# Attention transposes and attended rows on 64-row halves of TensorE's array, side by side in two PSUM banks

### Which function is being tuned?

```python
scores = scale * q @ k.T + slopes[h] * -(pos_q - pos_k)   # 0 <= pos_q - pos_k < 128, else -1e9
attn = exp(scores - max) / (sum + 1e-9)
x = (attn @ v) as [2304, 512]
logits = x @ w_gate + modality_bias[modality_id]
e = argmax(logits); gate = softmax(logits)[e]
x = gate * (relu(x @ w1[e]) @ w2[e])
out = ((x @ m_w1) * (x @ m_w2)) @ m_w3 @ m_wout
```

### What was edited?

A transpose of 128 rows becomes two transposes of 64 rows each, on the upper and the lower half of the array, which write 64 columns each into two PSUM banks. q and k are loaded in tiles of 128 rows, as v is, instead of 96 rows. The attended rows of the two heads are formed by two 64-row products of 72 columns, in two banks, in place of one 128-row product of 144 columns. The transposed probabilities then fill banks 2 and 3, which leaves three banks for the scores: they rotate over 0, 1 and 5. The copies of k's transposes go from VectorE to ScalarE, those of probability tiles 0, 1 and 3 from ScalarE to VectorE and of tile 2 the other way; the orders of TensorE, VectorE and ScalarE change with that. Normalising the attended rows is one VectorE instruction instead of three, and so is keeping their logits.

```diff
+        banks = [ctx.enter_context(nc.psum_tensor(f"bank{2 * j}and{2 * j + 1}", [P, 1024], F32))[:] for j in range(4)]
+        bank = [banks[j // 2][:, j % 2 * 512:j % 2 * 512 + 512] for j in range(8)]
...
-        def score_bank(i, j, h):
-            return (bank[0], bank[1], bank[3], bank[5])[(i + j) % 2 * 2 + h]
+        def score_bank(i, h):
+            return bank[((0, 1), (5, 0), (1, 5), (0, 1), (5, 0))[i][h]]
+        def two_banks(n):
+            return banks[n].rearrange("p (g c) -> p g c", g=2)
...
-            if i in (0, 1, 3):
-                return probT_by_act, p * 3 + (1, 2, 0, 3)[i]
-            return probT_by_dve, p * 2 + i // 2
+            if i == 2:
+                return probT_by_act, p + 1
+            return probT_by_dve, p * 4 + (1, 2, 0, 3, 4)[i]
...
+            def load_head(dst, src, landed):
+                sp.dma_start(dst[:, 0:QT - 1, :],
+                             src[:, 0:(QT - 1) * P, :].rearrange("o (i p) d -> p (o i) d", p=P)).then_inc(landed, 16)
+                sp.dma_start(dst[0:TAIL, QT - 1, :],
+                             src[:, (QT - 1) * P:S, :].rearrange("o p d -> p (o d)")).then_inc(landed, 16)
             def load_qk(p, j):
-                for h in range(2):
-                    for raw, src in ((q_raw[j], q_heads), (k_raw[j], k_heads)):
-                        sp.dma_start(raw[:, :, h, :],
-                                     src[ds(p * 2 + h, 1), :, :, :].rearrange("o p r d -> (o p) r d")).then_inc(qk_ld[j], 16)
+                for raw, src in ((q_raw[j], q_heads), (k_raw[j], k_heads)):
+                    for h in range(2):
+                        load_head(raw[:, :, h, :], src[ds(p * 2 + h, 1), :, :], qk_ld[j])
...
             def evac_probT(p, i):
                 act.wait_ge(probT_psum, p * QT + i + 1)
-                if i == 0:
-                    act.activation(probT[:, :, 0:P], bank[2].rearrange("p (h c) -> p h c", h=2)[:, :, 0:P],
-                                   ACT.Copy).then_inc(probT_by_act, 1)
-                else:
-                    act.activation(probT[:, :, i * 2 * P - P:i * 2 * P + P], bank[2].rearrange("p (h c) -> p h c", h=2),
-                                   ACT.Copy).then_inc(probT_by_act, 1)
+                act.activation(probT[:, i].rearrange("p h n (g t) -> p (h n) g t", g=2),
+                               two_banks(1)[:, :, 0:2 * P].rearrange("p g (b t) -> p b g t", t=HALF), ACT.Copy).then_inc(probT_by_act, 1)
+            def evac_columns(dst, n):
+                act.activation(dst[:, 0:(QT - 1) * P].rearrange("c (i g t) -> c g i t", g=2, t=HALF),
+                               two_banks(n)[:, :, 0:(QT - 1) * HALF].rearrange("c g (i t) -> c g i t", t=HALF), ACT.Copy)
+                return act.activation(dst[:, (QT - 1) * P:S], bank[2 * n][:, (QT - 1) * HALF:QT * HALF], ACT.Copy)
             def evac_qT(p, j):
                 act.wait_ge(qT_psum, p + 1)
-                dst = qT[j][:, 0:S].rearrange("c (p r) -> c r p", r=RPP)
-                for n in range(2):
-                    ins = act.activation(dst[:, n * 3:n * 3 + 3, :], bank[6 + n][:, 0:288].rearrange("c (r p) -> c r p", r=3), ACT.Copy)
-                ins.then_inc(qT_ready, 1)
+                evac_columns(qT[j], 3).then_inc(qT_ready, 1)
+            def evac_kT(p, j, n):
+                act.wait_ge(kT_psum, p + 1)
+                evac_columns(kT[j], n).then_inc(kT_ready, 1)
             def evac_oT(p):
@@ -573,25 +584,23 @@
                                    bias=neg_max[0:rows, u:u + 1], accum_out=rowsum[j][0:rows, i, h, :]).then_inc(prob_ready, 1)
             def pair(p, half, j, col, is_first, is_last):
-                if not is_first:
-                    exp_tile(p - 1, 1 - j, 4)
-                    evac_probT(p - 1, 3)
                 exp_tile(p, j, 0)
                 if not is_last:
                     evac_qT(p + 1, 1 - j)
                 exp_tile(p, j, 1)
-                evac_probT(p, 0)
+                if not is_last:
+                    evac_kT(p + 1, 1 - j, 3)
                 exp_tile(p, j, 2)
-                evac_probT(p, 1)
                 if not is_first:
                     evac_oT(p - 1)
+                evac_probT(p, 2)
                 exp_tile(p, j, 3)
+                exp_tile(p, j, 4)
             evac_qT(0, 0)
-            act.wait_ge(pads_set, 4)
+            evac_kT(0, 0, 0)
+            act.wait_ge(pads_set, 7)
             all_pairs(act, pair)
-            exp_tile(PAIRS - 1, 1, 4)
-            evac_probT(PAIRS - 1, 3)
             evac_oT(PAIRS - 1)
...
             def evac_probT(p, i):
                 dve.wait_ge(probT_psum, p * QT + i + 1)
-                src = bank[2].rearrange("p (h c) -> p h c", h=2)
+                if i == 0:
+                    dst, src = probT[:, 0, :, 1, :].rearrange("p b (g t) -> p b g t", g=2), two_banks(1)[:, :, 0:P]
+                elif i < QT - 1:
+                    dst, src = probT[:, i].rearrange("p h n (g t) -> p (h n) g t", g=2), two_banks(1)[:, :, 0:2 * P]
+                else:
+                    dst, src = probT[:, i, :, :, 0:HALF].rearrange("p h n t -> p (h n) t"), bank[2][:, 0:4 * HALF]
                 if i < QT - 1:
-                    parts = [(P, i * 2 * P - P, 0, 2 * P)]
+                    ins = dve.tensor_copy(dst, src.rearrange("p g (b t) -> p b g t", t=HALF))
                 else:
-                    parts = [(P, i * 2 * P - P, 0, TAIL), (TAIL, i * 2 * P, P, TAIL)]
-                for keys, to, of, n in parts:
-                    ins = dve.tensor_copy(probT[0:keys, :, to:to + n], src[0:keys, :, of:of + n])
+                    ins = dve.tensor_copy(dst, src.rearrange("p (b t) -> p b t", t=HALF))
                 ins.then_inc(probT_by_dve, 1)
...
+            def head_rows(lo, hi):
+                return two_banks(3)[:, :, 0:QT * OW].rearrange("p h (i w) -> p h i w", w=OW)[:, :, :, lo:hi]
...
+                dve.tensor_tensor(xo[j].rearrange("p i (h d) -> p h i d", h=2), head_rows(0, D),
+                                  rinv[j].rearrange("p i h o -> p h i o").broadcast_to([P, 2, QT, D]), ALU.mult).then_inc(normed, 1)
...
+                dve.tensor_tensor(lg_heads.rearrange("p i h e -> p h i e"), head_rows(D, OW),
+                                  rinv[j].rearrange("p i h o -> p h i o").broadcast_to([P, 2, QT, E]), ALU.mult).then_inc(lg_step, 1)
...
             def pair(p, half, j, col, is_first, is_last):
                 biased_scores(p, j, 0, is_first)
                 if not is_first:
+                    evac_probT(p - 1, 3)
+                biased_scores(p, j, 1, is_first)
+                if not is_first:
                     evac_probT(p - 1, 4)
-                biased_scores(p, j, 1, is_first)
                 biased_scores(p, j, 2, is_first)
-                if not is_last:
-                    evac_kT(p + 1, 1 - j, 6)
+                evac_probT(p, 0)
+                evac_probT(p, 1)
                 biased_scores(p, j, 3, is_first)
                 biased_scores(p, j, 4, is_first)
-                evac_probT(p, 2)
                 if not is_first:
                     attended_rows(p - 1, 1 - j)
...
+            def half_transposes(dst, src, halves):
+                for g in range(halves):
+                    rows = slice(g * HALF, (g + 1) * HALF)
+                    ins = pe.transpose(dst[g], src[rows], ident[rows, rows])
+                return ins
             def transpose_rows(raw, first_bank, done):
-                for n in range(RPP):
-                    ins = pe.transpose(bank[first_bank + n // 3][:, (n % 3) * 96:(n % 3 + 1) * 96],
-                                       raw[:, n, :, :].rearrange("p h d -> p (h d)"), ident[0:96, 0:96])
+                for i in range(QT):
+                    to = slice(i * HALF, (i + 1) * HALF)
+                    ins = half_transposes([bank[first_bank + g][:, to] for g in range(2)],
+                                          raw[:, i, :, :].rearrange("p h d -> p (h d)"), 2 if i < QT - 1 else 1)
                 ins.then_inc(done, 1)
             def scores(p, j, i):
                 _, _, rows, k0, nk, _ = unit(2 * i)
-                need(pe, neg_ready, (p * QT + i - 1) * 2)
+                if i == 0:
+                    need(pe, neg_ready, p * UNITS)
+                else:
+                    pe.wait_ge(neg_ready, p * UNITS + i * 2 - 1)
                 for h in range(2):
                     heads = slice(h * D, (h + 1) * D)
-                    ins = pe.matmul(score_bank(i, j, h)[:, 0:nk], qT[j][heads, i * P:(i + 1) * P], kT[j][heads, k0:k0 + nk],
+                    ins = pe.matmul(score_bank(i, h)[:, 0:nk], qT[j][heads, i * P:(i + 1) * P], kT[j][heads, k0:k0 + nk],
                                     start=True, stop=True)
                 ins.then_inc(s_psum, 1)
...
+                blocks = 2 if i else 1
                 for h in range(2):
-                    u = i * 2 + h
-                    _, _, rows, k0, nk, _ = unit(u)
```

(132 more changed lines are left out.)

### What did one profiled run look like?

How to read it: one execution, slowest core, us unless ns; L and a number is a source line. 1 busy time by engine, 2 the same in 40 slices (tenths; PEclk the granted TensorE clock), 3 DMA queues, 4 the chain that set the end, 5 groups by cost and what they waited for, 6 DMA issues and landing times.

```text
span 797.4 us, 14306 instructions
## 1 busy us (share of the span) xinstructions
PE 770.3 (97%) x4344; PEld 632.2 (79%) x4345; DVE 315.6 (40%) x911; ACT 222.5 (28%) x587; POOL 176.7 (22%) x194
## 2 busy tenths in 40 slices
PE   5999999999999999999999978999999999999996
PEld 4677777665457888888888868989999899998994
DVE  4677777776207544554455441121111211112111
ACT  3888878852331200000001103211211122121120
POOL 6011111116602510000002605222212222222221
PEclk9999999999999999999999998999999999999999
DMA  5443344807834420000001423010010100200001
GB/s 113 86 96 90 90 92 92 272 28 244 273 132 159 164 88 26 13 26 26 13 26 39 165 88 94 1 67 13 6 75 1 67 13 0 79 0 26 14 1 39
DMA packets 79142, 58.57 MB, mean 73 GB/s; under 512 B 64384, under 2 KB 64384, under 8 KB 79104
## 3 DMA queue, kind: packets, MB, share of 16 engines
q1 hardware_dynamic: 70848, 33.91, 15.8%
q10 hardware_dynamic: 5344, 14.68, 5.6%
q0 software_dynamic: 2912, 9.48, 3.1%
HBM read 42.55 MB, written 11.57 MB: 68 GB/s over the span
## 4 chain that ended last, share of the span: by engine, by line
PE 94%; DVE 2%; issue 1%; ACT 1%; DMA 0%; SPq 0%; DVEq 0%; POOL 0%; POOLq 0%; ACTq 0%
PE bank L1109 13%; PE bank L1111 13%; PE bank L1110 13%; PE bank L1401 8%; PE bank L1402 8%; PE bank L1403 8%; PE bank L1243 6%; PE bank L1126 5%; PE bank L1142 5%; PE bank L1158 4%; PE bank L1175 3%; PE bank L1116 2%; PE bank L1312 2%; PE bank L1286 1%; PE bank L1278 1%
## 5 line engine op out<-in xcount | busy, mean ns | idle before, releaser
L1401 PE MATMUL bank<-yT_hi,wall 128*128 128x384 f32 x384 | 129.4, 337 | 1.5 <-DVE yT_lo L1077 1.5
L1402 PE MATMUL bank<-yT_lo,wall 128*128 128x384 f32 x384 | 129.2, 336 | 0.0
L1403 PE MATMUL bank<-yT_hi,wall 128*128 128x384 f32 x384 | 129.1, 336 | 0.0
L1086 DVE TENSOR_TENSOR ab_sb<-a_sb,bank 128x384 f32<-128x384 f32 x48 | 26.6, 554 | 175.9 <-PE bank L1403 175.9
L482 POOL TENSOR_TENSOR wall<-stage,wall 128x2048 fp32r<-128x2048 f32 (+1 forms) x10 | 46.0, 4604 | 225.8 <-ACT wall L688 156.1
L505 POOL TENSOR_TENSOR abT_lo<-ab_sb,abT_hi 128x384 fp32r<-128x384 f32 x48 | 48.7, 1015 | 144.5 <-ACT abT_hi L713 144.5
L572 ACT ACTIVATE prob<-neg_s,neg_max 128x256 f32<-128x256 f32 (+2 forms) x160 | 73.7, 466 | 11.9 <-DVE neg_max L818 11.9
L1401 PEld LDWEIGHTS bank<-yT_hi,wall 128*128 128x128 f32 x384 | 72.8, 189 | 2.1 <-issue 1.9
L1402 PEld LDWEIGHTS bank<-yT_lo,wall 128*128 128x128 f32 x384 | 72.8, 190 | 0.2
L1403 PEld LDWEIGHTS bank<-yT_hi,wall 128*128 128x128 f32 x384 | 72.8, 190 | 0.0
L709 ACT ACTIVATE a_sb<-bank 128x384 f32<-128x384 f32 x48 | 23.6, 492 | 175.8 <-PE bank L1403 175.8
(11 more groups left out here) (198 smaller groups left out, 1191.4 us busy)
## 6 DMA issues: line engine op xcount, KB each, us to landing
stage<-in_moe_w ACTq DMA_DIRECT2D x12, 1024.0 KB, 5.0
x_cur<-x_sorted SPq DMA_DIRECT2D x28, 256.0 KB, 2.6
q_raw<-in_q SPq DMA_DIRECT2D x32, 144.0 KB, 3.1
k_raw<-in_k SPq DMA_DIRECT2D x32, 144.0 KB, 3.2
v_sb<-in_v SPq DMA_DIRECT2D x32, 128.0 KB, 2.3
late_w<-in_moe_w SPq DMA_DIRECT2D x8, 512.0 KB, 11.4
y_cur<-y_sb SPq DMA_DIRECT2D x5, 768.0 KB, 3.6
wout_sb<-in_moe_w_out SPq DMA_DIRECT2D x2, 1024.0 KB, 8.5
```

Source lines behind the costliest of these rows:

```text
L1401: pe.matmul(dst, wall[:, at:at + P], yT_hi[:, kc, :], start=(kc == 0), stop=False)
L1402: pe.matmul(dst, wall[:, at:at + P], yT_lo[:, kc, :], start=False, stop=False)
L1403: ins = pe.matmul(dst, wall[:, at + LO:at + LO + P], yT_hi[:, kc, :], start=False, stop=(kc == KC - 1))
```

### How long did it take before?

| | before |
| --- | --- |
| time, median of 3 runs | 798.22 us (798.22 to 798.38) |
| the profiled execution, its own time | 799.54 us |
| span of the profile | 797.4 us |
| TensorE's mean granted clock | 0.991 |
| busy: PE, PEld, DVE, ACT, POOL | 770.3, 632.2, 315.6, 222.5, 176.7 us |
| share of PE in the chain that ended last | 94% |

### What was expected?

The prediction took TensorE, busy throughout attention, as the bound: 1.5 us saved per pair less 0.4 to 0.6 of waits leaves about 1.0, over some 15.5 pairs 15.5 us. It forecast 783 us, between 773 and 793.

### What happened to the run time?

Change in run time: +0.46%.

| | before | after |
| --- | --- | --- |
| time, median of 17 runs | 798.36 us | 802.65 us |
| ratio, 95% interval | | 1.0046 (1.0034 to 1.0059) |
| the profiled execution, its own time | 799.54 us | 802.97 us |
| its span | 797.4 us | 801.1 us |
| TensorE's mean granted clock | 0.991 | 0.982 |

The account below looks back on a forecast made before the run.

Parts of the forecast that it names:

- what TensorE saves in a pair: Attention stage, one pair of heads: shorter transposes and attended rows save 1.0 to 2.0 us of 9.77, 1.5 in the middle.
- the 0.39 to 0.55 that the prediction gave: Group of four transposes, 0.66 us before: 0.39 if side-by-side pairs overlap fully, about 0.55 if weight loads bind.
- the 0.55 estimated: Weight loads of a transpose group: they double in number; four 64-row loads take 0.30 us, eight about 0.55.
- the 0.5 to 0.6 foreseen: Transposes of q and k in a pair: 0.71 us each would fall to 0.5 or 0.6 each.
- the 0.9 to 1.1 foreseen: Attended rows of a pair: TensorE's 1.53 us would fall to 0.9 or 1.1.
- the waits between engines: Within a pair in attention: new waits give back an estimated 0.4 to 0.6 us of TensorE's saving.
- the two waits foreseen: In a pair: scores wait for the previous tile's first maximum; VectorE stands between transposed tiles three times in four.
- The net gain of a pair: Attention, per pair: about 1.0 us left after the waits are taken off the saving.
- some 15.5 pairs: Whole attention stage: about 1.0 us gained in each of some 15.5 pairs, 15.5 us in all.
- should move forward by as much: TensorE's work behind attention: it starts earlier by the stage's whole gain, 15.5 us.
- The way to a slower kernel that the prediction named: Handoffs bind in attention: five score steps each wait 0.4 us, 2.0 lost against 1.5 saved, 806 us; chance of slower 0.07.

### Why the prediction failed

The prediction was 783 us, 15.5 us faster. The kernel came out 4.3 us slower, 802.65 us against 798.36.

**The main cause: loads that come too late for TensorE at both ends of attention, with half-clock stretches behind the waits.** TensorE loses 6.1 us at the start of attention and 7.6 us in its last pair but one, 13.7 together, against 9.25 gained in the 13 pairs between. Loading q and k in 128-row tiles takes eight issues a pair instead of four, because the last 64 rows need a load of their own, and SyncE needs 0.5 to 0.6 us for an issue of 16 KB as of 128 KB. Near the end, 4 MB of weights for the next stage go out ahead of the v loads of the last two pairs. At the old pace TensorE did not wait for that v; at the new pace it stands there for 3.84 us. From 160 to 168 us its granted clock is then 0.50; at the start it averages 0.575 from 28 to 36 us. With the weights loaded earlier, one load per pair, the changed kernel took 795.46 us; with the k loads of the first two pairs issued by ScalarE, 795.22; with both, 791.07, 0.96% under the kernel before. The old kernel with its q and k loads cut in two, and nothing else changed, took 801.82 us, 2.9 more than the 798.88 measured beside it: the issues alone are part of the loss at the start, not all of it.

**Right: what TensorE saves in a pair.** The prediction took 1.5 us off a pair's 9.77. Between 40 and 140 us TensorE of the changed kernel is busy 92.57 of 100 us (all 100 in the kernel before), and a pair takes 117.79 / 13 = 9.06, so it works 8.39 us and saves 1.38. The halves of a transpose do overlap: four pairs of them take 0.46 us, inside the 0.39 to 0.55 that the prediction gave from half-width transposes and weight loads. The weight loads were not the bound there: eight take 0.33 us, not the 0.55 estimated. The transposes of q fell to 0.47 us, a little under the 0.5 to 0.6 foreseen. The attended rows fell only to 1.17 us, above the 0.9 to 1.1 foreseen. Their 20 weight loads take as long, 1.23 us in the timeline, but as eight loads of that size take 0.33 among the transposes, what sets this pace stays open.

**A little low: the waits between engines.** The prediction put them at 0.4 to 0.6 us a pair; they are 9.06 - 8.39 = 0.67. Most of it is the two waits foreseen: of the 7.43 us without work between 40 and 140 us, 3.0 go to the first maximum of the tile before and 3.5 to VectorE's copy between two transposes. The net gain of a pair was 0.71 us, not 1.0, which is 3.8 us of the miss over 13 pairs.

**The step that failed: "some 15.5 pairs", and that what lies behind attention "should move forward by as much".** The sum took the saving of the middle pair and multiplied it by nearly all of the 16 pairs. Only 13 pairs had it, so 2.5 us of the forecast gain was never there, and the two ends lost 13.7 us, which the sum had at nothing. It did not price the eight issues a pair, which the diff shows, and did not ask when the loads land that a faster TensorE meets. In the kernel before, the two ends could be read: TensorE waited until 6.55 us for its first loads and was busy only 11.56 of the first 20 us, and the DMA engines were 85% busy between 140 and 160 us:

```profile
0.00:20.00 20.00, 11.56 (x58) 8.40 (x59) 8.65 (x36) 7.83 (x23) 13.67 (x48) 1.00 0.58 113
...
140.00:160.00 20.00, 20.00 (x174) 14.29 (x173) 14.82 (x73) 16.05 (x55) 2.81 (x5) 1.00 0.85 271
```

In the middle, where they were 41% busy, nothing of this shows.

**The way to a slower kernel that the prediction named did not happen.** It was that the handoffs between the engines bind, with 2 us lost in each pair; they cost 0.67. The kernel became slower by another way.

**The clock.** Between 28 and 36 us TensorE ran at a mean granted clock of 0.575 after waits of 0.92 us (for k) and 0.96 (for VectorE) in a thinly filled stretch (busy 2.93 of the 4 us from 24 to 28), and from 160 to 168 at 0.50 after standing still for 3.84. The lower level is 1.2 GHz, half of 2.4. The 8 us at 0.575 cost at most 3.4 us (an estimate: 8 x 0.425), more than those two waits. A wait of that length does not always bring it about: in the old kernel with its loads cut in two a wait of 0.92 us was followed by a clock of 1.00. With the weights loaded early the dip at the end is gone. With the k loads on ScalarE's queue the profile shows no dip at the start, but the durations are those of half pace until 29.6 us; with both edits full pace is reached by 23 us and kept to the end of attention. The Trainium skill, "TensorE: Matmul & The Clock Gate", section "HAM oscillation — how this bites in real kernels", says that a wait for DMA between bursts of products can leave the engine at half clock when it resumes; the traces agree, with 0.50 behind the wait for v.

**The queue.** "DMA: Bandwidth & Descriptors", section "Issuing engines are not separate DMA queues", in the Trainium skill says that issuing from several engines saves only the time of the issuing sequencer, and that this is usually small. The traces agree that one issue is the shorter part, 0.52 to 0.59 us against 2.1 to 2.3 us to landing, but here the issues add up: moving four issues for each of two pairs from SyncE to ScalarE was worth 7.4 us by the medians and 5.5 by the profiled launches, since at the start SyncE issues without a pause for 24 us and the loads are small.

### What carries over to other kernels?

A saving in the steady middle of a stage is kept only if the loads at both ends of it keep the new pace: ask for each load when it lands, when the faster engine will want it, and what stands ahead of it in its queue. Count the issues that a new layout needs, not only the bytes. Price a wait of TensorE together with the half-clock stretch that may follow: here the 3.84 us of waiting for v became 7.57 us lost.

### What did the runs show of the hardware?

- An issue on SyncE's queue takes about as long for 16 KB (0.52 us) as for 128 KB (0.59 us); behind 4 MB of other loads one issue took 4.71 us.
- Two 64-row transposes in two banks overlap well: eight follow one another in 84.03 - 83.73 = 0.30 us, 37 ns each, against 80 ns for the 64-column transposes of the kernel before (four in 91.98 - 91.66 = 0.32 us). The 64-row products of 72 columns take 1.17 us for 20 instructions, 58 ns each.
- In the first 24 us the granted clock is shown as 1.00, yet the nine transposes of k at the start of the changed kernel take 0.81 us, those of q in the middle of the stage 0.47. The early stretch is better read from the durations. By them two launches with the same start reached full pace at different times, by 23 us and at 29.6 us.
